# Gate and value of the first expert layer: seven products of halves (Strassen) in place of eight

## The diff under test

The layer now runs in 12 pairs of tiles, with all 768 tokens of a batch at a time. The 512 inputs, the 256 outputs of a pair and the 768 tokens are each cut in two; gate, and then value, are made as seven products of such halves or of sums of halves (Strassen's scheme in Winograd's form), each of 6 matmuls of 128x384 with the same three-part split. GpSimd makes the sums of the weights (four of 128x256 for the gate and four for the value of each pair) and of the tokens. They are split like the weights, so a pair now has five items to split (gate, its sums, value, its sums, out), which are done in ten pieces of 128x512. The results of the products are added on the way out of two alternating PSUM banks, by the vector engine (11 of 14) and ScalarE (3 of 14). The projections of a pair are issued among the products of the next pair. Buffers are shared out anew: 5 in place of 6 for raw weights, 9 slots (11 in the second expert layer) in place of 10 for split ones.

The core of the diff:

```diff
-    STAGES = 6
-    SLOTS = 10
+    STAGES = 5
+    SLOTS, MORE_SLOTS = 9, 2
...
+    x_ops = alloc(ctx, "x_ops", [P, PRODUCTS, 2, KD // 2, HALF], f32r)
     w_split = alloc(ctx, "w_split", [P, SLOTS, 2, ITEM], f32r)
...
+    RESULTS = ((0, 0), (1, 1), (1, 0), (0, 1))
+    A_OPS = (xr[:, 0:KH, 0:HALF], xs[:, 1], xr[:, KH:KD, 0:HALF], xr[:, 0:KH, HALF:S], xs[:, 0], xr[:, KH:KD, HALF:S],
+             xs[:, 2])
+    B_OPS = ((0, 0, 2), (1, 0, 1), (0, 4, 2), (1, 2, 1), (1, 4, 1), (1, 6, 1), (0, 5, 2))
...
+    MOVED_ACT, MOVED_DVE = (0, 2, 7), (1, 3, 4, 5, 6, 8, 9, 10, 11, 12, 13)
...
+    DOWN_AFTER = (0, 3, 6, 10)
...
+    PIECES_AT = {0: 1, 2: 1, 3: 2, 5: 1, 6: 2, 7: 2, 8: 1}
...
-        def gate_and_value(s):
-            b, fp, fb, half = steps[s]
-            base = (b * FPAIRS + fp) * 3
-            cols = slice(half * HALF, (half + 1) * HALF)
-            if s % PER_B == 0:
-                pe.wait_ge(s_xt_lo, 8 * (b + 1))
-            for side, bank in enumerate((G_BANK, V_BANK)):
-                i = base + side
-                if side == 0 and s > 0:
-                    pe.wait_ge(s_silu, s)
-                elif side == 1 and s > 0:
-                    pe.wait_ge(s_act, s)
-                    if FIRST_TURN <= s < FIRST_TURN + 2 * KD:
-                        pe.wait_ge(s_xt_lo, 8 + s - FIRST_TURN + 1)
-                    if b > 0 and FIRST_SCORE <= s % PER_B < FIRST_SCORE + NB:
-                        wait_yt(pe, (b - 1) * NB + s % PER_B - FIRST_SCORE)
-                if fb == 0 and half == 0:
-                    wait_item(pe, i)
-                n = 0
-                for kk in range(KD):
-                    w = slice((kk * 2 + fb) * P, (kk * 2 + fb + 1) * P)
-                    for wt, x in ((w_hi, xt_hi), (w_hi, xt_lo), (w_lo, xt_hi)):
-                        m = pe.matmul(psum[:, bank, 0:HALF], wt[:, i % SLOTS, w], x[b][:, kk, cols],
-                                      start=(n == 0), stop=(n == 3 * KD - 1))
-                        n += 1
-                m.then_inc(s_gv)
+        def product(pr, at):
+            b, fp = divmod(pr, FPAIRS)
+            side, n = divmod(at, PRODUCTS)
+            if at >= 2:
+                wait_moved(pe, pr, at - 2)
+            elif pr > 0:
+                wait_moved(pe, pr - 1, at - 2 + 2 * PRODUCTS)
...
+            i = KINDS * pr + 2 * side
+            if n < 2:
+                wait_item(pe, i + n)
+            if fp == 0 and side == 0:
+                pe.wait_ge(s_x_hi, PRODUCTS * b + n + 1)
+                pe.wait_ge(s_x_lo, PRODUCTS * b + n + 1)
+            of_sums, tile, step = B_OPS[n]
+            for kk in range(KH):
+                w = slice((tile + step * kk) * P, (tile + step * kk + 1) * P)
+                for k, (part, x_part) in enumerate(((0, 0), (0, 1), (1, 0))):
+                    m = pe.matmul(psum[:, bank_of(at), 0:HALF], weight(i + of_sums, part)[:, w], x_ops[:, n, x_part, kk],
+                                  start=(n in (0, 1, 4) and kk == 0 and k == 0), stop=(kk == KH - 1 and k == 2),
+                                  skip_group_check=True)
+            m.then_inc(s_prod)
...
+        for pr in range(PAIRS):
+            for at in range(2 * PRODUCTS):
+                product(pr, at)
...
+                if pr > 0 and at in DOWN_AFTER:
+                    project_out(pr - 1, DOWN_AFTER.index(at))
+        for c in range(4):
+            project_out(PAIRS - 1, c)
...
+        def move_m1(pr, side):
+            act.wait_ge(s_prod, n_prod(pr, PRODUCTS * side))
+            if pr > 0:
+                wait_moved(act, pr - 1, PRODUCTS * side + 5)
+            act.copy(m1[pr // FPAIRS][:, side], psum[:, bank_of(PRODUCTS * side), 0:HALF]).then_inc(s_moved_act)
+        def silu_c11(pr):
+            act.wait_ge(s_prod, n_prod(pr, 2))
+            if pr > 0:
+                act.wait_ge(s_act_lo, 4 * (pr - 1) + 1)
+            act.activation(sg[pr // FPAIRS][:, 0], psum[:, EVEN_BANK, 0:HALF], ACT.Silu).then_inc(s_moved_act)
+        def silu(pr, c):
+            wait_moved(act, pr, 3 + c)
+            act.activation(sg[pr // FPAIRS][:, c], sg[pr // FPAIRS][:, c], ACT.Silu).then_inc(s_silu)
+        def act_split_hi(pr, c):
+            if c == 0:
+                wait_moved(act, pr, 9)
+            else:
+                act.wait_ge(s_mult, 3 * pr + c)
+            if pr == 0 and c == 0:
+                act.wait_ge(s_scaled, GROUPS)
+            if pr > 0:
+                act.wait_ge(s_y, n_y(pr - 1, c))
+            act.copy(act_hi[:, c], sg[pr // FPAIRS][:, c]).then_inc(s_act_hi)
...
+        def split_x_lo(b, n):
+            dve.wait_ge(s_x_hi, PRODUCTS * b + n + 1)
+            dve.tensor_tensor(x_ops[:, n, 1], A_OPS[n], x_ops[:, n, 0].bitcast(f32), ALU.subtract).then_inc(s_x_lo)
...
+        def split_item_lo(i, piece):
+            cols = slice(0, ITEM) if piece is None else slice(piece * BANK, (piece + 1) * BANK)
+            dve.wait_ge(s_hi, n_pieces(i, 1 if piece is None else piece))
+            dve.tensor_tensor(weight(i, 1)[:, cols], weight_raw[:, i % STAGES, cols], weight(i, 0)[:, cols].bitcast(f32),
                               ALU.subtract).then_inc(s_lo)
...
+        def values_at(pr, c):
+            return (tmp[:, :], u2[pr // FPAIRS][:, 0], u3[:, :])[c - 1]
+        def add_out(pr, at):
+            b = pr // FPAIRS
+            side, n = divmod(at, PRODUCTS)
+            bank = psum[:, bank_of(at), 0:HALF]
+            dve.wait_ge(s_prod, n_prod(pr, at))
+            if n == 1:
+                wait_moved(dve, pr, PRODUCTS * side)
+                if pr > 0:
+                    wait_moved(dve, pr - 1, PRODUCTS * side + 6)
+                    if side == 0:
+                        dve.wait_ge(s_mult, 3 * (pr - 1) + 2)
+                dst, src = u2[b][:, side], m1[b][:, side]
+            elif n == 3:
+                if side == 1:
+                    wait_moved(dve, pr, 4)
+                elif pr > 0:
+                    wait_moved(dve, pr - 1, PRODUCTS + 4)
+                    dve.wait_ge(s_mult, 3 * (pr - 1) + 3)
+                dst, src = u3[:, :], m1[b][:, side]
+            else:
+                c = n - 3
+                src = (u3[:, :], m1[b][:, side], u2[b][:, side])[c - 1]
+                if c != 2:
+                    wait_moved(dve, pr, PRODUCTS * side + (3 if c == 1 else 1))
+                if side == 0:
+                    dst = sg[b][:, c]
+                    if pr > 0:
+                        dve.wait_ge(s_act_hi, 4 * (pr - 1) + c + 1)
+                        dve.wait_ge(s_act_lo, 4 * (pr - 1) + c + 1)
+                else:
+                    dst = values_at(pr, c)
+                    if c == 1 and pr > 0:
+                        dve.wait_ge(s_mult, 3 * (pr - 1) + 1)
+                    elif c == 2:
+                        wait_moved(dve, pr, 6)
+                    elif c == 3:
+                        wait_moved(dve, pr, PRODUCTS + 4)
+            dve.tensor_tensor(dst, bank, src, ALU.add).then_inc(s_moved_dve)
+        def gate_c11(pr):
+            dve.wait_ge(s_prod, n_prod(pr, PRODUCTS + 2))
+            wait_moved(dve, pr, 2)
+            dst = sg[pr // FPAIRS][:, 0]
+            dve.tensor_tensor(dst, dst, psum[:, ODD_BANK, 0:HALF], ALU.mult).then_inc(s_moved_dve)
+        def gate_values(pr, c):
+            wait_moved(dve, pr, PRODUCTS + 3 + c)
+            dve.wait_ge(s_silu, 3 * pr + c)
+            dst = sg[pr // FPAIRS][:, c]
+            dve.tensor_tensor(dst, dst, values_at(pr, c), ALU.mult).then_inc(s_mult)
+        def act_split_lo(pr, c):
+            dve.wait_ge(s_act_hi, 4 * pr + c + 1)
+            dve.tensor_tensor(act_lo[:, c], sg[pr // FPAIRS][:, c], act_hi[:, c].bitcast(f32),
+                              ALU.subtract).then_inc(s_act_lo)
...
+        for pr in range(PAIRS):
+            b, fp = divmod(pr, FPAIRS)
+            for at in range(2 * PRODUCTS):
+                if at == PRODUCTS + 2:
+                    gate_c11(pr)
+                elif at in MOVED_DVE:
+                    add_out(pr, at)
+                if at == 0 and pr > 0:
+                    gate_values(pr - 1, 2)
+                    gate_values(pr - 1, 3)
+                if at == 1 and pr > 0:
+                    act_split_lo(pr - 1, 2)
+                if at == 2 and pr > 0:
+                    act_split_lo(pr - 1, 3)
+                if at == 10:
+                    act_split_lo(pr, 0)
+                if at == 12:
+                    gate_values(pr, 1)
+                if at == 13:
+                    act_split_lo(pr, 1)
+                for i, piece in PUMP["product", pr, at]:
+                    split_item_lo(i, piece)
+                if b + 1 < B and fp == SPLIT_PAIR and at >= 9:
+                    split_x_lo(b + 1, at - 9)
+                if b > 0 and fp == 0 and at < 2:
+                    split_x_lo(b, 5 + at)
...
+        gate_values(PAIRS - 1, 2)
+        gate_values(PAIRS - 1, 3)
+        act_split_lo(PAIRS - 1, 2)
```

(218 more changed lines are left out.)

401 lines of the change are left out of this document (200 added, 201 removed).

## What the kernel has to compute

```python
def reference(**kwargs):
    ...
    attn_out = _attn_ref(**attn_kwargs)          # 2 x 8 heads, 768 positions, 64 wide, masked by hash bucket
    B, H, S, D = attn_out.shape
    x = np.ascontiguousarray(attn_out.transpose(0, 2, 1, 3)).reshape(B * S, H * D)   # 1536 tokens x 512
    x = _moe_ref(x=x, **moe_kwargs)
    return _moe2_ref(x=x, **moe2_kwargs)         # every token to one of 8 experts, or past them

def _moe_ref(x, w_gate, w_val, w_out, rms_g):
    rms = np.sqrt(np.mean(x * x, axis=-1, keepdims=True) + 1e-06)
    xn = x / rms * rms_g
    g = xn @ w_gate                              # 1536 x 512 @ 512 x 1536
    silu = g * (1.0 / (1.0 + np.exp(-g)))
    val = xn @ w_val                             # 512 x 1536
    return (silu * val @ w_out).astype(np.float32)   # 1536 x 512
```

## Baseline

| | |
|---|---|
| median of three executions (lowest to highest) | 737.85 us (736.71 to 738.75) |
| the profiled execution: its time / its span | 740.31 us / 738.5 us |
| TensorE matmul busy | 705.9 us, 96% of the span, 4225 instructions |
| vector engine busy | 460.8 us, 62% |
| ScalarE busy | 416.5 us, 56% |
| GpSimd busy | 170.1 us, 23% |
| chain of waits: gate and value matmuls (L577) | 27% of the span |
| chain of waits: matmuls of the projection (L597) | 14% of the span |

### Profiler output for the unedited kernel

One profiled execution on the slowest core, in us unless ns is written; L12 is line 12 of the kernel. 1 busy time (PEld: TensorE's weight loads), 2 busy tenths in 40 slices (PEclk: granted clock), 3 DMA queues, 4 the chain that ended last, 5 costly groups with the idle time before them and its releaser, 6 DMA issues.

```text
span 738.5 us, 12159 instructions
## 1 busy us (share of the span) xinstructions
PE 705.9 (96%) x4225; PEld 647.6 (88%) x4225; DVE 460.8 (62%) x869; ACT 416.5 (56%) x804; POOL 170.1 (23%) x379
## 2 busy tenths in 40 slices
PE   5999999999899998999999999999999999899997
PEld 4899999999788897999999999999999998688885
DVE  2999988999788888553243334223233235399995
ACT  2988888889777787553233324223223233377782
POOL 6545545445644421003000000000000001112201
PEclk9999999999999999999999999999999997899999
DMA  4132120217020001451121126111112123499992
GB/s 150 33 97 71 38 87 23 87 51 229 23 87 23 22 23 50 149 171 56 32 86 44 43 86 228 58 58 58 58 58 86 55 103 132 139 299 380 350 378 77
DMA packets 43873, 78.97 MB, mean 107 GB/s; under 512 B 3993, under 2 KB 22433, under 8 KB 43808
## 3 DMA queue, kind: packets, MB, share of 16 engines
q1 hardware_dynamic: 41680, 74.26, 30.1%
q0 software_dynamic: 1280, 3.65, 1.4%
q10 hardware_dynamic: 848, 0.22, 0.1%
HBM read 63.99 MB, written 8.39 MB: 98 GB/s over the span
## 4 chain that ended last, share of the span: by engine, by line
PE 61%; DVE 1%; issue 1%; ACT 1%; DMA 1%; POOL 0%; POOLq 0%; ACTq 0%; DVEq 0%
PE psum L577 27%; PE psum L597 14%; PE psum L713 6%; PE psum L753 6%; PE psum L615 2%; PE psum L503 1%; PE psum L489 1%; PE psum L730 1%; PE psum L607 1%; DMA x_g<-y_rows,gather_row 1%; PE psum L690 1%; PE psum L519 0%; PE psum L479 0%; PE psum L480 0%; DVE w_split L1041 0%
## 5 line engine op out<-in xcount | busy, mean ns | idle before, releaser
L577 PE MATMUL psum<-xt_hi,w_split 128*128 128x384 f32 x768 | 204.8, 337 | 0.6 <-DVE tokens L1027 0.6
L577 PEld LDWEIGHTS psum<-xt_hi,w_split 128*128 128x128 f32 x768 | 139.5, 188 | 2.3 <-DVE tokens L1027 0.9
L1041 DVE TENSOR_TENSOR w_split<-weight_raw,w_split 128x1024 fp32r<-128x1024 f32 x100 | 118.8, 1220 | 23.2 <-ACT w_split L829 23.0
L577 PE MATMUL psum<-xt_lo,w_split 128*128 128x384 f32 x384 | 128.5, 335 | 0.0
L1111 DVE TENSOR_TENSOR act_raw<-silu,psum 128x384 f32<-128x384 f32 x48 | 26.6, 554 | 146.1 <-PE psum L577 146.1
L829 ACT CAST w_split<-weight_raw 128x1024 fp32r<-128x1024 f32 x100 | 102.3, 1052 | 10.9 <-DMA weight_raw<-in_moe_w_dram 9.7
L797 ACT CAST et_hi<-psum 128x384 fp32r<-128x384 f32 x192 | 88.8, 488 | 34.2 <-PE psum L489 33.5
L1008 DVE CUSTOM_DVE_ANT_0 masked<-psum,penalty 128x768 f32<-128x768 f32 x96 | 91.3, 951 | 22.5 <-issue 12.1
L1017 DVE TENSOR_TENSOR et_lo<-psum,et_hi 128x384 fp32r<-128x384 f32 x192 | 97.0, 545 | 1.1 <-ACT et_hi L797 0.9
L804 ACT ACTIVATE exps<-masked,row_bias 128x768 f32<-128x768 f32 x96 | 91.2, 950 | 9.1 <-DVE row_bias L1008 8.7
L489 PE MATMUL psum<-ident,exps 128*128 128x128 f32 x576 | 92.0, 273 | 2.7 <-ACT exps L804 1.9
(11 more groups left out here) (148 smaller groups left out, 1148.6 us busy)
## 6 DMA issues: line engine op xcount, KB each, us to landing
weight_raw<-in_moe_w_dram SPq DMA_DIRECT2D x64, 512.0 KB, 5.7
q_lh<-q_hl SPq DMA_DIRECT2D x32, 192.0 KB, 2.9
weight_raw<-in_moe_w_gate_dram SPq DMA_DIRECT2D x12, 512.0 KB, 3.5
weight_raw<-in_moe_w_val_dram SPq DMA_DIRECT2D x12, 512.0 KB, 3.6
weight_raw<-in_moe_w_out_dram SPq DMA_DIRECT2D x12, 512.0 KB, 3.7
v_raw<-in_v_dram SPq DMA_DIRECT2D x8, 384.0 KB, 4.9
y_rows<-tokens SPq DMA_DIRECT2D x12, 256.0 KB, 2.8
out_dram<-tokens SPq DMA_DIRECT2D x12, 256.0 KB, 2.9
```

The costliest lines, as they stand in the source:

```text
L577: m = pe.matmul(psum[:, bank, 0:HALF], wt[:, i % SLOTS, w], x[b][:, kk, cols], start=(n == 0), stop=(n == 3 * KD - 1))
L1041: dve.tensor_tensor(w_lo[:, i % SLOTS], weight_raw[:, i % STAGES], w_hi[:, i % SLOTS].bitcast(f32), ALU.subtract).then_inc(s_lo)
```

## Expected

TensorE's matmuls were taken to set the first expert layer's time; 737.85 - 25.1 + 13 is about 726 us, with 724 us taken as likeliest since the waits may be smaller, range 713 to 735.

## On the chip

New time over old: 1.0279, so slower.

The changed kernel takes 758.13 us (median of four, 756.27 to 761.46); beside it the kernel before took 738.15 us. The ratio is 1.0279, with a 95% interval of 1.0239 to 1.0318: slower by 20 us.

The account below looks back on a forecast made before the run.

Parts of the forecast that it names:

- 10 had been allowed: First expert layer: 4 us for read-out waits, 3 us for the first pair, 3 us for splitting the second batch's operands.
- The saving, 144 matmuls of 0.174 us or 25.1 us: First expert layer: a pair needs 84 matmuls in place of 96; over 12 pairs 25.1 us leave the path.
- the 22.9 forecast: TensorE's time for a pair in us: 14 products of 1.045 us plus 4 projections of 2.08 us.
- 4 us for waits at the read-outs: Two banks give each read-out only 1.045 us where no projection lies between, about six times a pair; 4 us added.
- Engine sums: Per pair, about 16.5 us of vector work and some 8 us on GpSimd were said to fit TensorE's 22.9 us.
- strongest way to slower: Read-outs late at nearly every product behind splits awaiting ScalarE: 0.3 us in each of 168 gives 763 us; break-even 0.15.
- 3 us for the first pair: First pair of the first expert layer: 3 us added because it has no projections between its products.
- 3 us for splitting the second batch's tokens: Where the second batch's operands are split: seven more 0.9 us operations on both engines in a few products, 3 us added.
- some 8 us: GpSimd in each pair: eight sums of 128x256, at most 1.015 us each, meant to be hidden.
- 3 us for the end of the attention and the tail: Around the end of the attention and the tail: 3 us added to the time.

## Looking back

### Why the prediction was wrong

The forecast was 724 us, faster by 14; measured was 758.13, slower by 20. The main cause lies in the first expert layer: the 25.1 us that the missing matmuls save there were lost again, and 5.5 us more, 30.6 us in all, where 10 had been allowed. The largest part that a run isolates is the order of work in the queues of ScalarE and the vector engine, by which the two PSUM banks came free too late. Moving two half-size weight splits (128x512) of each pair from behind product 7 to behind product 10 (of 14, counted from 0), and nothing else, took the kernel from 758.13 to 745.39 us and the layer from 327.1 to 313.2 us. With nearly all of GpSimd's weight sums left out instead, the layer fell by 9.5 us; with both edits it fell by 21.9. Of the other 8.7 us, 5.1 are in the first pair (19.7 us where its matmuls need 14.6); no run takes them further apart. Outside the layer, 6.4 us were lost in the second expert layer, which has a weight buffer fewer, and 4.1 us ahead of the first product.

- **The saving, 144 matmuls of 0.174 us or 25.1 us: right.** All are gone, and with the two splits moved a late pair takes 23.0 us against the 22.9 forecast and the four steps of 6.27, 25.1 in all, that it replaces.
- **The step that failed first: 4 us for waits at the read-outs.** Engine sums (16.5 us of vector work in a pair of 22.9) were taken as room, and the queue's order was given a small allowance. The read-out of product 8 stood behind two splits that waited for ScalarE, so product 10 started about 1.2 us late in eight of the twelve pairs and 1.4 and 1.6 us late in the first and the last: 13.3 us in all. With the two splits moved this wait was gone in every pair, and the layer fell by 13.9 us. The prediction had named this mechanism as its strongest way to slower, with a break-even of 0.15 us for each of 168 products, and gave slower a chance of 0.08. The loss came to 30.6 / 168 = 0.18 us, but in a few places, not at nearly every product, and not by this mechanism alone. So the mechanism was seen, and its size was not worked out by following the queue.
- **3 us for the first pair: too small.** It took 24.98 us where its matmuls need 14.6, so 10.4 us were lost. No projections lie between its products; 5.3 us of it are waits ahead of four products, the longest (2.56 us) for a read-out that stood behind splits of tokens and weights; and the granted clock was 0.50, which is 1.2 GHz, for 10.2 us in and around these waits. With GpSimd's weight sums nearly left out the pair took 19.97 us, and the clock stayed at 2.4 GHz.
- **3 us for splitting the second batch's tokens: about right.** In the trace the pairs 4 to 6, in which they are summed and split, take 26.80, 24.55 and 25.65 us, 3.5 us more than three late pairs of 24.5; no run isolates this.
- **GpSimd was forecast to be hidden, "some 8 us" in a pair: wrong in kind.** Its own time did fit, but while it adds, the vector engine's operations on two SBUF operands take up to twice as long (1.09 against 0.55 us). With the weight sums of all pairs but the first cut to 2 of 128 columns, the layer fell by 9.5 us and the first pair by 5.0, and the time to 747.23 us.
- **The weight buffers, 6 to 5: left out of the sum.** The second expert layer lost 6.4 us. In the kernel before, that edit alone made it 11.0 us longer (748.85 us); with the splits moved, a sixth buffer there, with the order of loads that goes with it, made it 11.1 us shorter. Why the changed kernel lost less than the 11.0 us no run shows.
- **3 us for the end of the attention and the tail: about right for the first.** The first product started 4.1 us later than before; no run isolates this, the trace alone shows splits of the tokens ahead of the masking. The loss behind the layer is the one just named.

Undoing two of these, the place of two splits and the missing buffer, gives 736.18 us, 0.9965 of the kernel before (0.9943 to 0.9987). Its first layer takes 314.5 us against 321.6 before, so the scheme gains 7 of the 25 us there. Of the other 18 us, the first pair takes 8.8 (23.39 against 14.6); GpSimd's interference is in the rest and in the first pair too, and how much of each it makes here was not measured. Its first product starts 5.4 us later than before.

### What to carry to other kernels

When each result has to leave a bank within one short product, an engine's total load says little: list what stands in its queue ahead of each read-out, and what that waits for in turn, and put all other work behind the read-outs that have slack. A buffer given up for one stage is paid for in another: check every stage that shares the ring of buffers, above all one where TensorE is only just fed.

### What the runs showed of the hardware

GpSimd's sums slowed the vector engine's operations on two SBUF operands. In the timeline of the changed kernel (start us, length us, engine, line), both stand together:

```profile
326.81 1.06 POOL L1550 TENSOR_TENSOR weight_raw<-weight_raw 128x256 f32<-128x256 f32 x1
327.20 1.09 DVE L1324 TENSOR_TENSOR tokens<-tokens 128x384 f32<-128x384 f32 x1
327.84 1.05 POOL L1552 TENSOR_TENSOR weight_raw<-weight_raw 128x256 f32<-128x256 f32 x1
328.21 1.09 DVE L1324 TENSOR_TENSOR tokens<-tokens,u 128x384 f32<-128x384 f32 x1
```

The group of the same operation in the kernel with the weight sums cut to 2 of 128 columns (busy us, mean ns, idle before):

```profile
L1324 DVE TENSOR_TENSOR tokens<-tokens,u 128x384 f32<-128x384 f32 x12 | 6.6, 549 | 0.0
```

The product of two SBUF operands takes 1.09 us beside GpSimd's sums; the same operation (L1324, tokens and u) takes 0.549 us on average where the sums are cut to 2 of 128 columns. In the changed kernel itself its median is 0.553 us, since most of these products meet no sum. With one operand in PSUM it takes 0.54 to 0.56 us with and without them. A sum of 128x256 on GpSimd took 0.73 us at its shortest and 1.45 us at its longest; that the vector engine is what lengthens it is not shown by a run. The Trainium skill, "SBUF — State Buffer", section "SBUF: two separate sides", says that a vector operation with two SBUF inputs and a GpSimd operation that reads SBUF take the same pair of ports in turn, each for its whole length. The trace agrees on the vector engine's side, by the 1.09 against 0.549 us; that each holds the ports for its whole length is not shown. In the attention, where GpSimd is busy for 142 of the first 296 us of the kernel before, the vector engine's operation of 128x384 with one operand in PSUM took 0.545 us.
